# A fused attention and two-expert-layer kernel: one normalising round, one PSUM bank and the first loads put elsewhere

### What does this kernel compute?

```python
kv = np.einsum('bhsd,bhse->bhde', k, v)              # (4, 8, 576, 64) each
out = np.einsum('bhsd,bhde->bhse', q, kv)
out = out / np.sqrt(np.mean(out * out, axis=-1, keepdims=True) + 1e-06) * g_norm
x = out.transpose(0, 2, 1, 3).reshape(2304, 512)

h = x @ w_in                                         # 512 x 2048
x = (np.maximum(h, 0.0) + alpha * np.minimum(h, 0.0)) @ w_out

logits = x @ w_gate                                  # 8 experts
P = np.exp(logits - logits.max())
for _ in range(8):
    P /= P.sum(1, keepdims=True) + 1e-09
    P /= P.sum(0, keepdims=True) + 1e-09
    P *= N / E
for e in range(E):
    out2 += P[:, e:e + 1] * (np.maximum(x @ w1[e], 0.0) @ w2[e])
```

### Which lines change?

In turn 0, k and v are loaded before q and multiplied before q is turned. In unit 0, block C12 gets bank 5 in place of the side bank, so M5 of unit 0 no longer waits for the low part of C11, nor M1 of unit 1 for that of C12; the turned x of turn TAIL_X + 1 goes to banks 0 and 1. The even normalising rounds move from behind M4 to behind M7 (position 4), with a small ScalarE copy ahead that clears the spare columns, and VectorE does such a round ahead of tile 3's sum and C12's sum. In the expert units VectorE copies tile 4 before the low part of C21.

```diff
         def x_bank(n, j):
-            return ps[:, 7 if n < TAIL_X else 4 + j, 0:HALF]
+            return ps[:, 7 if n < TAIL_X else j if n == TAIL_X + 1 else 4 + j, 0:HALF]
-        def side_bank(u):
-            return ps[:, 7 - u % 2, 0:BLK]
+        def side_bank(u, j=C11):
+            return ps[:, 5 if u == 0 and j == C12 else 7 - u % 2, 0:BLK]
-        COLUMNS_AT = {(GATE_UNIT + 1 + (r + 1) // 2, 6 if r % 2 == 0 else 2): r for r in range(ROUNDS)}
+        COLUMNS_AT = {(GATE_UNIT + 1 + (r + 1) // 2, 4 if r % 2 == 0 else 2): r for r in range(ROUNDS)}
...
# sync: load_qkv
-                for j, src in enumerate((q, k, v)):
+                for j in (1, 2, 0) if b == 0 and i == 0 else (0, 1, 2):
+                    src = (q, k, v)[j]
...
                     sp.wait_ge(kv_done, HEAD_PAIRS * (b - 1) + i + 1)
+                    sp.wait_ge(q_turned, HEAD_PAIRS * (b - 1) + i + 1)
...
# scalar
+                if n == 0:
+                    take_kv(0)
                 take_q(n)
...
-                take_kv(n)
+                if n >= 1:
+                    take_kv(n)
...
+                if (u, 4) in COLUMNS_AT:
+                    nc.scalar.activation(spare(u)[:, 0:EXPERTS], wg[:, 0, EXPERTS:2 * EXPERTS], ACT.Copy)\
+                        .then_inc(spare_zero, 1)
...
# vector: step
                     block_sum(u, 1, M7, chain_bank(u), m5s[:, :], 3, c22[:, :])
+                take_columns(u, 4)
+                gates(u, 4)
                 take_sum(u, 3)
...
                     else:
+                        take_sum(u, 4)
                         take_rest(u, C21)
-                take_sum(u, 4)
-                gates(u, 6)
+                if mlp(u):
+                    take_sum(u, 4)
...
# tensor
-            pe.wait_ge(const_ready, 2)
-            for n in range(TURNS):
+            pe.wait_ge(const_ready, 7)
+            multiply_kv(0)
+            spread_kv(0)
+            turn_q(0)
+            for n in range(1, TURNS):
...
-                        pe.wait_ge(side_lo, 2 * u)
+                        pe.wait_ge(side_lo, 2 * u if u > 1 else 1)
...
-                    if (u - 1, 6) in COLUMNS_AT:
-                        pe.wait_ge(cols_taken, COLUMNS_AT[u - 1, 6] + 1)
...
                 elif i == M5:
-                    if u < FIRST_S:
+                    if u == 0:
+                        pe.wait_ge(x_ready, 2 * (TAIL_X + 1))
+                    elif u < FIRST_S:
                         pe.wait_ge(side_lo, 2 * u + 1)
...
                 elif i == M3:
                     pe.wait_ge(snap, 3 * u + 3)
+                    if (u, 4) in COLUMNS_AT:
+                        pe.wait_ge(cols_taken, COLUMNS_AT[u, 4] + 1)
...
# tensor: gates
-                pe.wait_ge(side_lo, 2 * u + (1 if i == 2 else 2))
+                if i == 4:
+                    pe.wait_ge(spare_zero, (r + 2) // 2)
+                else:
+                    pe.wait_ge(side_lo, 2 * u + (1 if i == 2 else 2))
...
-                    nc.tensor.matmul(spare(u)[:, 0:EXPERTS], ones[:, :], cpart[:, :], start=True, stop=True)\
+                    nc.tensor.matmul(spare(u)[:, 0:EXPERTS], ones[:, :], cpart[:, :], start=i == 2, stop=True,
+                                     skip_group_check=True)\
```

More of the change, by code:

```diff
@@ L230, in moe_program @@
         max_part = sem("max_part")
+        spare_zero = sem("spare_zero")
         max_turned = sem("max_turned")
@@ L926, in side_high @@
                     sc.wait_ge(c_done, 3 * u + (1 if j == C11 else 3))
-                nc.scalar.activation(hh[:, u % 2, 0, j, :], side_bank(u), ACT.Copy if mlp(u) else ACT.Relu)\
+                nc.scalar.activation(hh[:, u % 2, 0, j, :], side_bank(u, j), ACT.Copy if mlp(u) else ACT.Relu)\
                     .then_inc(side_hi, 1)
@@ L1114, in step @@
                 sc.wait_ge(m_done, PRODUCTS * u + M5 + 1)
-                nc.scalar.activation(m5s[:, :], side_bank(u), ACT.Copy).then_inc(snap, 1)
+                nc.scalar.activation(m5s[:, :], side_bank(u, C12), ACT.Copy).then_inc(snap, 1)
+                if (u, 4) in COLUMNS_AT:
+                    nc.scalar.activation(spare(u)[:, 0:EXPERTS], wg[:, 0, EXPERTS:2 * EXPERTS], ACT.Copy)\
+                        .then_inc(spare_zero, 1)
                 take_x2(u, 3)
@@ L1229, in side_sum @@
                 at = 0 if j == C11 else 2
-                block_sum(u, at, product, side_bank(u), add, kept, side_bank(u))
+                block_sum(u, at, product, side_bank(u, j), add, kept, side_bank(u, j))
                 if mlp(u):
                     dve.wait_ge(c_done, 3 * u + at + 1)
-                    leaky(u, (C11, C12).index(j), j, side_bank(u), side_bank(u))
+                    leaky(u, (C11, C12).index(j), j, side_bank(u, j), side_bank(u, j))
             def side_split(u, j):
                 dve.wait_ge(side_hi, 2 * u + (C11, C12).index(j) + 1)
-                low_part(u, j, side_bank(u)).then_inc(side_lo, 1)
+                low_part(u, j, side_bank(u, j)).then_inc(side_lo, 1)
             def take_sum(u, t):
@@ L1594, in turn_x @@
                     pe.wait_ge(x_ready, 2 * n + j)
-                else:
+                elif n == TAIL_X:
                     pe.wait_ge(qT_ready, TURNS)
-                    if n > TAIL_X:
-                        pe.wait_ge(x_ready, 2 * (n - 1) + j + 1)
+                elif n == TAIL_X + 2:
+                    pe.wait_ge(x_ready, 2 * (TAIL_X + 1))
+                    pe.wait_ge(side_lo, 2)
                 for t in range(TG // 2):
@@ L1614, in _ @@
                     turn_x(n - 3, 0)
-                if n == 0:
-                    pe.wait_ge(const_ready, 7)
                 multiply_kv(n)
@@ L1619, in _ @@
                     turn_x(n - 3, 1)
-                if n >= 1:
-                    multiply_q(n - 1)
+                multiply_q(n - 1)
                 spread_kv(n)
@@ L1636, in product @@
                 s = stage_of(u)
-                bank = side_bank(u) if i in (M2, M5, M3) else chain_bank(u)
+                bank = chain_bank(u) if i in (M1, M6, M7, M4) else side_bank(u, C11 if i == M2 else C12)
                 w = WEIGHT_OF[i]
@@ L1703, in second @@
                     pe.wait_ge(xs_ready, TURNS - 1 if t < 2 else TURNS)
+                    if t < 2:
+                        pe.wait_ge(x_ready, 2 * (TURNS - 1))
                     if t >= 4:
```

### What did one profiled run look like?

The page is one execution under the profiler, slowest core; times in us unless marked ns, Lnnn a source line. Parts: engine busy times, 40 slices in busy tenths (PEclk is TensorE's granted clock), DMA queues, the critical chain, the costliest instruction groups (busy, mean ns, idle before and its releaser), DMA issues.

```text
span 1936.6 us, 30597 instructions
## 1 busy us (share of the span) xinstructions
PE 1905.5 (98%) x10836; PEld 1794.8 (93%) x10836; DVE 1213.0 (63%) x2111; ACT 809.0 (42%) x1500; POOL 1297.1 (67%) x975
## 2 busy tenths in 40 slices
PE   8999999999999999999999999999999999999997
PEld 7888888888888889889899999999999999999996
DVE  4656556554465433455577777677677777776775
ACT  5644444444434444444433333334433343343332
POOL 2766566565677777778757667778766776676673
PEclk9999999999999999999999999999999999999999
DMA  9422122123667777777787777777777777777773
GB/s 255 118 75 66 55 71 70 56 66 124 235 230 251 254 250 250 254 246 251 261 289 240 221 232 235 239 224 229 226 236 245 230 241 215 235 236 236 225 238 102
DMA packets 306902, 388.01 MB, mean 200 GB/s; under 512 B 21152, under 2 KB 209728, under 8 KB 306752
## 3 DMA queue, kind: packets, MB, share of 16 engines
q1 hardware_dynamic: 306032, 386.03, 62.8%
q10 hardware_dynamic: 720, 0.03, 0.0%
HBM read 288.91 MB, written 97.07 MB: 199 GB/s over the span
## 4 chain that ended last, share of the span: by engine, by line
PE 95%; DVE 2%; DMA 1%; ACT 1%; issue 0%; SPq 0%; ACTq 0%; DVEq 0%
PE ps L1692 15%; PE ps L1694 15%; PE ps L1695 15%; PE ps L1758 8%; PE ps L1724 8%; PE ps L1760 8%; PE ps L1759 8%; PE ps L1723 8%; PE ps L1722 8%; PE ps L1586 1%; PE ps L1569 1%; DMA w2f<-w2c 0%; PE ps L1600 0%; PE ps L1789 0%; PE ps L1554 0%
## 5 line engine op out<-in xcount | busy, mean ns | idle before, releaser
L1692 PE MATMUL ps<-ring_parts,w1h 128*128 128x384 f32 x1552 | 521.4, 336 | 3.2 <-DVE hh L1213 2.8
L1695 PE MATMUL ps<-ring_parts,w1l 128*128 128x384 f32 x1552 | 519.0, 334 | 0.0
L1388 DVE TENSOR_TENSOR eacc<-ps,eacc 128x384 f32<-128x384 f32 x500 | 311.7, 648 | 224.6 <-PE ps L1760 224.5
L710 POOL TENSOR_TENSOR w1l<-raw,w1h 128x768 fp32r<-128x768 f32 x120 | 226.0, 1884 | 156.7 <-PE ps L1695 155.9
L1694 PE MATMUL ps<-x_parts,w1h 128*128 128x384 f32 x960 | 321.7, 335 | 0.0
L1692 PEld LDWEIGHTS ps<-ring_parts,w1h 128*128 128x128 f32 x1552 | 291.5, 188 | 19.6 <-issue 5.5
L1758 PE MATMUL ps<-gparts,w2f 128*128 128x384 f32 x896 | 304.4, 340 | 3.5 <-DVE eacc L1388 2.1
L1760 PE MATMUL ps<-gparts,w2f 128*128 128x384 f32 x896 | 299.8, 335 | 0.0
L1759 PE MATMUL ps<-gparts,w2f 128*128 128x384 f32 x896 | 299.7, 334 | 0.0
L1695 PEld LDWEIGHTS ps<-ring_parts,w1l 128*128 128x128 f32 x1552 | 291.3, 188 | 0.0
L1724 PE MATMUL ps<-w2p,hh 128*128 128x512 f32 x672 | 266.7, 397 | 0.0
(11 more groups left out here) (165 smaller groups left out, 3560.1 us busy)
## 6 DMA issues: line engine op xcount, KB each, us to landing
w2f<-w2c SPq DMA_DIRECT2D x448, 256.0 KB, 4.6
raw<-in_moe_w SPq DMA_DIRECT2D x192, 256.0 KB, 3.9
w1h<-w1c SPq DMA_DIRECT2D x64, 512.0 KB, 5.8
w1l<-w1c SPq DMA_DIRECT2D x64, 512.0 KB, 7.5
w2c<-w2p SPq DMA_DIRECT2D x96, 256.0 KB, 5.3
w1c<-w1h SPq DMA_DIRECT2D x32, 512.0 KB, 5.3
w1c<-w1l SPq DMA_DIRECT2D x32, 512.0 KB, 6.2
w2c<-t2h SPq DMA_DIRECT2D x32, 512.0 KB, 2.9
```

The source lines that it names most:

```text
L710: nc.gpsimd.tensor_tensor(w1l[:, u % 2, B22:T1, :].rearrange("p m c -> p (m c)"), r[:, KW:4 * KW], w1h[:, u % 2, B22:T1, :].rearrange("p m ...
L1388: nc.vector.tensor_tensor(dst, src, dst, ALU.add).then_inc(e_taken, 1)
L1692: nc.tensor.matmul(bank, wh, xh, start=(i in (M1, M5) or i == M2 and u <= FIRST_S) and kt == 0, stop=False, skip_group_check=True)
L1695: last = nc.tensor.matmul(bank, wl, xh, start=False, stop=kt == KH - 1, skip_group_check=True)
```

### What were the times without the change?

| | before |
|---|---|
| median of 3 runs | 1938.73 us |
| lowest, highest | 1937.62, 1942.96 us |
| the profiled execution, its own time | 1938.42 us |
| its span in the profile | 1936.6 us |
| PE busy | 1905.5 us (98%) |
| VectorE (DVE) busy | 1213.0 us (63%) |
| ScalarE (ACT) busy | 809.0 us (42%) |
| GpSimd (POOL) busy | 1297.1 us (67%) |
| PE's share of the chain that ended last | 95% |

### What was expected?

TensorE was taken to bound the kernel, busy 1905.5 of 1936.6 us. Unit 0, start and gates were to win 0.8 + 0.2 + 1.2 = 2.2 us, so 1936.5 us, range 1933.6 to 1939.2.

### Did it help?

| | before | after |
|---|---|---|
| median | 1939.08 us (4 runs) | 1956.79 us (4 runs) |
| lowest, highest | 1937.62, 1942.96 us | 1954.60, 1959.99 us |
| the profiled execution, its own time | 1938.42 us | 1954.60 us |
| its span in the profile | 1936.6 us | 1952.8 us |
| PE busy | 1905.5 us | 1910.8 us |

The account below looks back on a forecast made before the run.

Parts of the forecast that it names:

- the price of the moved normalising round: Gates, even rounds: C12's sum comes some 2.5 us later, M1 may wait up to 0.7 us in four units.
- the round taken as "about 4 us": Gates: the moved round, with its 1.94 us multiplication, stands ahead of C12's sum, where VectorE has 1.82 us idle.
- the strongest way to a slower time: Gates: C12 over 3 us late in four units, M1 and M2 waiting 1 us each; 4 us more, 1940.2 us.
- Gates, the saving: Odd rounds: 2.4 us of waiting for a late VectorE goes; 1.2 us counted as won for the gates.
- Unit 0: M5 of unit 0 and M1 of unit 1: shorter waits, most of M1's 2.1 us moving to M2; 0.8 us won.
- Start: Turn 0: k and v land sooner, but turning q queues behind them; 0.2 us won, between 0.7 lost and 1 won.

### Why was the prediction wrong?

The prediction was 1936.5 us, some 2 us faster, with at most 1939.2 us; measured were 1956.79 us against 1939.08 us before. The main cause is in one step, the price of the moved normalising round: it held up TensorE for 13.4 us in four waits, where the sum allowed 1.2 us. With some 6.4 us for the slower clock that came with these waits (an estimate from three rounds) and less 2.4 us saved, that is some 17 us, which is the loss.

**What made it slower.** In each unit VectorE sums a block C22 and then a block C12, and the first product of the next unit, M1, needs C12's low part. A normalising round of the gates is a chain of small VectorE operations, and every second one of the eight was moved. Their new place behind M7, between the two sums, lies where GpSimd does three subtractions in a row (1.84, 2.47 and 2.37 us). Three of the round's VectorE operations, with their inputs in SBUF only, ended each time just after a GpSimd one and took 1.90, 1.93 and 2.12 us in the first round. With GpSimd held back until the round was over, and nothing else changed, they took 0.31, 0.18 and 0.31 us, and the kernel was level with the one before (ratio 1.0005, 0.9995 to 1.0014). With the rounds put back alone it was level as well (0.9994, 0.9984 to 1.0005). The Trainium skill, "SBUF — State Buffer", section "Who interferes with whom", says that VectorE and GpSimd share a pair of SBUF ports as an exclusive lock, which a VectorE instruction needs if it has two SBUF inputs or runs in a two-port mode, and that reductions never contend. The trace agrees: the reductions (0.30 us) and the sum that reads PSUM (0.56 us) kept their length beside GpSimd.

**The step that failed: the round taken as "about 4 us".** The prediction read the round's length from its old place, with one slow operation (1.94 us) in it, and took that length along to the new one. It did not ask why that operation took 1.94 us where the same line takes 0.31 us in the odd rounds. It was the mark of GpSimd: the operation started at 558.28 and ended at 560.22 us, 0.17 us after this one of GpSimd's in the kernel before:

```profile
557.65 2.40 POOL L723 TENSOR_TENSOR w2p<-raw,w2p 128x1024 fp32r<-128x1024 f32 x1
```

In the other three even rounds before it ended 0.15 to 0.17 us after the same GpSimd line. So in the old place the round met the end of GpSimd's long subtractions and was held by one of them; in the new one it meets three and is held three times, and takes 7.53 us (516.92 to 524.45). C12's sum was forecast some 2.5 us later (about 4 us less the 1.82 us that VectorE had idle there would be 2.2); it came 7.93 us after C22's sum in place of 2.38 us, 5.55 us later. M1 was forecast to wait up to 0.7 us in four units; it waited 3.34, 3.71, 3.38 and 2.93 us, 13.4 us in all. The mechanism, C12 delayed and M1 waiting for it, was named, even as the strongest way to a slower time. Its size was wrong: by a factor of about five against the 0.7 us at most, of eleven against the 1.2 us that the sum took off for all four units. The slower case put 4 us for waits of 1 us at each of M1 and M2 in four units, which would be 8 us, and neither reaches what was measured.

**A term that was missing: the clock.** Around each of these waits the granted clock fell (to a mean of 0.60 over the 4 us behind the first), and matmuls of 384 columns took 0.52 us in place of 0.33 us. The two levels are 1.2 and 2.4 GHz. With TensorE kept busy by matmuls of zeros in these waits, while VectorE was as late as before, the clock stayed at 1.00, and three rounds cost 8.26 us in place of 13.06 us. So the slower clock is worth 1.6 us a round on average.

**Gates, the saving.** The 2.4 us that TensorE had waited at the column sums of the odd rounds did go, as forecast. Together over three rounds: waits before M1 10.02 us, less 2.44 us saved, plus 4.80 us for the clock is 12.38 us of the 13.06 us by which the stage grew; the other 0.7 us was not traced.

**Unit 0, right in this trace.** In unit 0, C12's own PSUM bank was to win 0.8 us, most of the 2.1 us before M1 of unit 1 moving to the product behind it, M2. M2 now waits 2.01 us for VectorE's operation that frees its bank, and from M1 of unit 0 to one place in unit 1 it is 16.78 us (71.42 to 88.20) in place of 17.74 us (70.69 to 88.43): 0.96 us won. It does not always come out so. With the matmuls of zeros in the gates the same stretch took 16.76 us, but with the rounds put back 18.37 us and with GpSimd held back 18.34 us, longer than in the kernel before: M2's wait was as long there (2.05 and 2.02 us), but behind it the granted clock fell to 0.50 for a while. With the rounds put back, from 2.4 us after M2's start (the window, its length, PE's busy us and matmuls, the granted clock, the DMA share and GB/s):

```profile
90.00:92.00 2.00, 2.00 (x7) 0.50 0.01 2
```

The changed kernel, from 2.1 us after M2's start:

```profile
86.00:88.00 2.00, 2.00 (x16) 1.00 0.00 0
```

**Start, a loss in place of a gain.** Loading and multiplying k and v first was to win 0.2 us; M1 of unit 0 came 0.73 us later, and in the traces of the three experiments 2.05 to 4.35 us later than in the one trace of the kernel before. The first product of k and v began at 5.44 in place of 7.81 us, and three turns later TensorE was still 1.2 us ahead (18.66 against 19.87 us). But in the rest of the attention it stood still for 3.47 us in place of 1.47 us, most of it (2.61 us) in four stops for which the profile shows no releaser (one of 0.57 us before). What they are stays open; they come at the same instructions in the experiments' traces, with other lengths (three of the four with GpSimd held back, all four in the other two). In time, what is left of the change without the moved rounds cannot be told from nothing (ratio 0.9994, 0.9984 to 1.0005).

### What carries over to other kernels?

When a chain of operations is moved, price it by what runs beside it at the new place, not by its length at the old one; one operation that takes several times as long as its twin elsewhere is a sign to look at the other engine's timeline. A move that saves an engine's late waits can put more work ahead of what the critical engine needs next, so the room ahead of that need has to be measured against the chain's longest price. And a wait of TensorE of some three microseconds costs more than its own length here, since the matmuls behind it run at the slower clock; a wait of two did so in some traces and not in others, so one trace is not enough to price it.

### What did the runs show of the hardware?

- Three VectorE operations of 18 to 144 columns with SBUF inputs took 1.90 to 2.12 us in the first moved round (1.47 to 2.13 us over the four), while GpSimd subtractions were running, and 0.18 to 0.31 us when these were held back; reductions, reciprocals and the sums reading PSUM took the same either way. In that round they ended 0.04 to 0.16 us after the GpSimd operation.
- With 2.93 to 3.71 us without work on TensorE the granted clock fell in all four cases; the stretches of 4 us in question show means of 0.50 to 0.72. It was back at 1.00 some 4 us after M1's start in three cases and some 6 us after it in the third. The same stretches filled with matmuls of zeros, and waits of 0.38 to 1.03 us behind them, show 1.00 throughout. The length of a wait did not decide it alone: behind M2's wait of 2.0 us in unit 1 the granted clock was 0.50 for at least 2 us with the rounds put back (90 to 92 us) and with GpSimd held back (88 to 90 us), and 1.00 in the changed kernel and with TensorE filled; the 2.07 us before M1 in the kernel before left it at 1.00. The Trainium skill, "TensorE: Matmul & The Clock Gate", section "What's actually happening", tells the same two levels, half and full rate set by how busy the engine has been; the rows from 523 to 530 us are in line with it.
- The matmuls of zeros kept the clock up as real ones do, and were worth 4.80 us over three rounds, from 64.67 to 59.87 us, in a stage where TensorE had to wait in any case.
